# Router logits in the first outputs, and 42 mixed units held three times in one 126-row tile

### What is the reference?

```python
    c /= c.sum(1, keepdims=True) + 1e-09
    return (c @ slot_out).astype(np.float32)
...
    skip_score = x @ w_skip
    do_compute = skip_score > 0
    out = x.copy()
...
    logits = xc @ w_gate
    e_idx = np.argmax(logits, axis=1)
...
    for e in range(E):
        mask = e_idx == e
        if not mask.any():
            continue
        h = np.maximum(xc[mask] @ w1[e], 0.0)
        y[mask] = gate_w[mask, None] * (h @ w2[e])
    out[do_compute] = xc + y
```

### What was edited?

- The logits become the first 10 columns of a first output: so4 is ordered (logits, values), a first output writes 394 columns into its bank, at an offset of 10 columns per group, so that the logits of all 24 tiles stay in the banks 0 to 3. The 24 narrow products are gone. Routing is done once for all tiles, later in VectorE's order, and so are the count and the gate's sums (VectorE instead of GpSimd).
- Up to 42 mixed units in place of 64, held three times in 126 rows: the third copy goes with the low part of the weights, `wx3 = wx + nu * wx_hi`, with nu = -1 from row 84 on. A token tile's y is two products.
- ScalarE takes 15 first outputs in place of 20, VectorE 9 in place of 4. GpSimd adds the y of 10 tiles in place of 5 (u odd, below 20), VectorE 14 in place of 19.
- A group's tokens are interleaved over its four tiles, and the stores go out in 9 DMAs in place of 24.
- The bound by which a unit is called mixed has the factor 1.002 in place of 1.01. The first outputs stand between the parts of product_g, and a few waits and fillers are moved or dropped.

```diff
-    ITEMS = F // PICKS
+    UNITS = P // 3
+    ITEMS = (F + UNITS - 1) // UNITS
...
+    STORED = (2, 4, 8, 12, 16, 20, 22, 23, 24)
...
-        outv = out.rearrange("(u p) d -> p u d", p=P)
+        outv = out.rearrange("(g q t) d -> q g t d", q=P, t=GT)
...
-            return u not in (8, 13, 19, 22)
+            return u not in (1, 3, 5, 7, 9, 11, 13, 19, 21)
...
+        def output_ps(u):
+
+            at_col = u // GT * NR
+            return bank[u % GT][:, at_col:at_col + NR + DM]
+
+        logits_ps = ps[:, 0:GT, 0:GROUPS * NR].rearrange("p t (g r) -> p t g r", r=NR)
...
-            return u % GT == 2 and u < TILES - GT
+            return u % 2 == 1 and u < TILES - GT
...
+            for end_ in STORED:
+                sp.wait_ge(y_dve, sum(not by_pool(u) for u in range(end_)))
+                sp.wait_ge(y_pool, sum(by_pool(u) for u in range(end_)))
+                store(first, end_ - first)
+                first = end_
...
-            dve.tensor_scalar(reach_row[:], rad_all[:, 0:1].to_broadcast([1, P]), 1.01 * SLOTS * SLOTS, 1e-6,
+            dve.tensor_scalar(reach_row[:], rad_all[:, 0:1].to_broadcast([1, P]), 1.002 * SLOTS * SLOTS, 1e-6,
...
+            def shift_logits():
+                dve.wait_ge(x2_act, n_scalar)
+                link(dve.tensor_copy(logit[:].rearrange("p (g t) r -> p t g r", t=GT), logits_ps))
+                link(dve.tensor_reduce(rc[:], lg, AX, ALU.max))
+                dve.tensor_tensor(ra[:], lg, bcast(rc[:], 2, E), ALU.subtract).then_inc(route_shift, 1)
+
+            def choose_expert():
+                link(dve.tensor_tensor(rb[:], lg, bcast(rc[:], 2, E), ALU.is_equal))
+                link(dve.tensor_tensor(rb[:], rb[:], bcast(prio[:], 1, TILES), ALU.mult))
+                dve.tensor_scalar(rd[:], logit[:, :, E:E + 1].squeeze(2), 0.0, float(2 * E), ALU.is_le, ALU.mult)
+                link(dve.tensor_reduce(rc[:], rb[:], AX, ALU.max))
+                link(dve.tensor_tensor(rc[:], rc[:], rd[:], ALU.add))
+                dve.tensor_tensor(routed[:], rb[:], bcast(rc[:], 2, E), ALU.is_equal).then_inc(routed_ready, 1)
+
+            def gate_sums():
+                dve.wait_ge(route_exp, 1)
+                link(dve.tensor_reduce(rs1[:], ra[:], AX, ALU.add))
+                link(dve.tensor_scalar(rs1[:], rs1[:], EPS, None, ALU.add))
+                dve.reciprocal(rs1[:], rs1[:]).then_inc(gate_sum, 1)
...
             count_items(0, 0.0)
             low_of_g(0)
-            take_x2(by_vector[3])
+            shift_logits()
+            choose_expert()
             take_w_part(0)
             low_of_h(0, 0)
             low_of_m(0)
-            low_of_w(0)
+            gate_sums()
+            rows_of_w(0)
+            dve.wait_ge(count_done, 1)
+            dve.tensor_reduce(near[:], count_ps.rearrange("p (u e) -> p e u", e=E), AX, ALU.max).then_inc(near_ready, 1)
             low_of_h(1, 0)
...
-                pe.matmul(bank[u % 4][:, 0:DM], c4[:, u * P:(u + 1) * P], so4[:, 0:DM], start=True, stop=True).then_inc(x2_done, 1)
-
-            for u in range(TILES):
                 if u == (GROUPS - 1) * GT:
                     pe.wait_ge(c4_ready, GROUPS)
-                last = pe.matmul(rl_bank(u // RT)[:, u % RT * NR:(u % RT + RL_REP) * NR].rearrange("p (o r) -> p o r", r=NR), c4[:, u * P:(u + 1) * P],
-                                 bcast(so4[:, DM:DM + NR], 1, RL_REP), start=True, stop=True, skip_group_check=True)
...
+                pe.matmul(output_ps(u), c4[:, u * P:(u + 1) * P], so4[:], start=True, stop=True, skip_group_check=True).then_inc(x2_done, 1)
...
-                    pe.matmul(bank[t][:, 0:DM], h2[g % HB][:, cols], wx_hi[:], start=False, stop=False)
-                    if g == 0 and t == 0:
-                        pe.wait_ge(wx_lo_ready, n + 1)
-                    pe.matmul(bank[t][:, 0:DM], h2[g % HB][:, cols], wx_lo[:], start=False, stop=True).then_inc(y_made, 1)
+                        if g == 0:
+                            pe.wait_ge(wx3_ready, n + 1)
+                    pe.matmul(bank[t][:, 0:DM], h2[g % HB][:, cols], wx3[:], start=False, stop=True).then_inc(y_made, 1)
...
-            count(0)
-            first_outputs(U_EARLY, U_COUNT)
-            pe.wait_ge(near2_ready, 1)
-            count(1)
-            first_outputs(U_COUNT, 15)
-            product_g(0)
-            first_outputs(15, 17)
+            first_outputs(0, 11)
+            product_g(0, lambda k: first_outputs(11 + 2 * (k - 1), 11 + 2 * k) if k else None)
+            first_outputs(15, 18)
             columns_of_g(0)
-            first_outputs(17, 18)
+            first_outputs(18, 20)
             offsets(0)
             linear_part(0)
-            first_outputs(18, 22)
+            first_outputs(20, 22)
             picked_g(0, 0)
             picked_w(0, range(FH))
             first_outputs(22, TILES)
             columns_of_picked(0)
+            linear_rows(0)
             picked_w(0, range(FH, FT))
             pe.wait_ge(g4_ready, 1)
             hidden(0, 0)
-            linear_rows(0)
             picked_rows(0)
             hidden(1, 0)
             pe.wait_ge(m4_ready, 1)
-            hidden(2, 0)
+            pe.wait_ge(routed_ready, 1)
+            pe.matmul(count_ps, ones_col[:], routed[:].rearrange("p u e -> p (u e)"), start=True, stop=True).then_inc(count_done, 1)
```

More of the change, by code:

```diff
@@ L53, in build @@
     AHEAD_RAW = NRAW - 1
[L54 to L58, removed]
+    STORED = (2, 4, 8, 12, 16, 20, 22, 23, 24)
+    STORES = len(STORED)
+    SO_REP, KEEP = 12, 8
+    assert C == P and B == GE == REP == P // SLOTS and HALVES == 2 and FT == 2 * REP and SIDES == 2 and UNITS <= PICKS
     spot = [(nc.sbuf_base + 31) // 32 * 32]
@@ L84, in build @@
     mean_t = sb("mean_t", [P, KD])
+    nu = sb("nu", [P, 1])
     assert spot[0] <= lt_end, (spot[0], lt_end)
@@ L198, in build @@
     routed = sb("routed", [P, TILES, E])
-    near, near2 = sb("near", [1, E]), sb("near2", [1, E])
+    near = sb("near", [1, E])
+    logit = sb("logit", [P, TILES, NR])
     exp_any = sb("exp_any", [1, E])
@@ L383, in h1t_bank, with x2_ps @@
             return bank[(4 if G == 0 else 0) + k]
-        def rl_bank(h):
-            return bank[5 - h][:, 0:(RT + RL_REP - 1) * NR]
+        def x2_ps(u):
+            at_col = u // GT * NR + NR
+            return bank[u % GT][:, at_col:at_col + DM]
+        def output_ps(u):
+            at_col = u // GT * NR
+            return bank[u % GT][:, at_col:at_col + NR + DM]
+        logits_ps = ps[:, 0:GT, 0:GROUPS * NR].rearrange("p t (g r) -> p t g r", r=NR)
         so_t_ps = bank[5][:, 0:KD * SLOTS].rearrange("p (k s) -> p k s", s=SLOTS)
@@ L393, in build @@
         total_ps = bank[4][0:1, SMALL + 2 * FT:SMALL + 2 * FT + 1]
-        norms_ps = bank[5][:, NF - FT:NF]
+        norms_ps = bank[7][:, NF - FT:NF]
         gt_ps = bank[6][:, 0:FJ].rearrange("p (o s) -> p o s", s=SLOTS)
-        m_part_ps, m_ps = bank[5][:, 0:DM], bank[5][:, 0:DM]
+        m_part_ps, m_ps = bank[6][:, 0:DM], bank[6][:, 0:DM]
         g_part_ps = bank[7][:, FJ:FJ + GW]
-        w_part_ps, wx_ps = bank[6][:, 0:DM], bank[7][:, 0:DM]
+        w_part_ps, wx_ps = bank[5][:, 0:DM], bank[7][:, 0:DM]
+        count_ps = bank[6][0:1, 0:TILES * E]
         gx_ps = bank[7][:, 0:P]
@@ L402, in hidden_bank @@
         def hidden_bank(g):
-            return bank[(4, 6, 5, 7)[g % HB]]
+            return bank[4 + g % HB]
         def by_pool(u):
-            return u % GT == 2 and u < TILES - GT
+            return u % 2 == 1 and u < TILES - GT
         n_pool = sum(by_pool(u) for u in range(TILES))
@@ L599, in _ @@
             load_expert(load_first_expert(sp))
-            for u in range(TILES):
-                sp.wait_ge(*((y_pool, evacuated[u][1]) if by_pool(u) else evacuated[u]))
-                store(u, 1)
+            first = 0
+            for end_ in STORED:
[3 more added lines that the diff above has]
+                first = end_
             ni = routed_work(sp, expert, item)
-            sp.wait_ge(stored, fixed(ni * (16 * TILES)))
+            sp.wait_ge(stored, fixed((ni - 1) * (16 * TILES) + 16 * STORES))
             sp.sem_inc(finished, 1)
@@ L689, in _ @@
                 pool.wait_ge(sel_set, 4 + rep)
+            of_unit = same_side[:, 0:3 * UNITS].rearrange("p (i m) -> p i m", i=3)
             for side in range(SIDES):
-                last = pool.tensor_tensor(same_side[:], same_side[:], bcast(ident[:, side * PICKS:(side + 1) * PICKS], 1, SIDES), ALU.add).then_inc(sel_set, 1)
+                last = pool.tensor_tensor(of_unit, of_unit, bcast(ident[:, side * PICKS:side * PICKS + UNITS], 1, 3), ALU.add).then_inc(sel_set, 1)
                 pool.wait_ge(sel_set, 4 + REP + side)
+            pool.affine_select(out=nu[:], in_=nu[:], compare_op=ALU.is_ge, fill=0.0, base=-2 * UNITS,
+                               pattern=[[0, 1]], channel_multiplier=1)
             pool.affine_select(out=upper[:], in_=upper[:], compare_op=ALU.is_gt, fill=0.0, base=0,
```

(81 more changed lines are left out.)

55 lines of the change are left out of this document (21 added, 34 removed).

### What does the profiler show before the change?

The page is one execution under the profiler, slowest core; times in us unless marked ns, Lnnn a source line. Parts: engine busy times, 40 slices in busy tenths (PEclk is TensorE's granted clock), DMA queues, the critical chain, the costliest instruction groups (busy, mean ns, idle before and its releaser), DMA issues.

```text
span 212.2 us, 6686 instructions
## 1 busy us (share of the span) xinstructions
PE 197.4 (93%) x2592; PEld 145.6 (69%) x2593; DVE 152.5 (72%) x379; ACT 62.6 (30%) x145; POOL 86.5 (41%) x163
## 2 busy tenths in 40 slices
PE   6899989999999999999999999998999979999970
PEld 6887778888888888888877764434455744458770
DVE  2869998888879887988797643785470561769890
ACT  0311322232222222322322452142030482653510
POOL 2088878445544454564330300468430001121330
PEclk9999999999999999999999999999999999999998
DMA  4999999998886979599959999999400393002696
GB/s 131 264 253 240 290 276 300 254 283 250 232 284 196 305 195 293 155 307 283 299 177 397 424 353 426 432 429 425 185 3 0 119 335 142 2 0 74 243 365 218
DMA packets 22146, 52.18 MB, mean 246 GB/s; under 512 B 4832, under 2 KB 13536, under 8 KB 21088
## 3 DMA queue, kind: packets, MB, share of 16 engines
q1 hardware_dynamic: 18656, 46.48, 66.1%
q10 hardware_dynamic: 3456, 5.25, 9.2%
HBM read 46.99 MB, written 4.72 MB: 244 GB/s over the span
## 4 chain that ended last, share of the span: by engine, by line
PE 80%; DVE 6%; SPq 3%; issue 3%; DMA 3%; ACT 2%; DVEq 0%; ACTq 0%
PE ps L1452 11%; PE ps L1394 11%; PE ps L1475 6%; PE ps L1414 6%; PE ps L1603 5%; PE ps L1622 5%; PE ps L1483 5%; PE ps L1464 4%; PE ps L1428 4%; DMA raw<-rT 3%; PE ps L1493 2%; PE ps L1684 2%; SPq L478 2%; PE ps L1540 2%; PE ps L1794 2%
## 5 line engine op out<-in xcount | busy, mean ns | idle before, releaser
L640 POOL TENSOR_TENSOR kt<-raw,dec_k 128x512 f32<-128x512 f32 x23 | 36.8, 1600 | 38.5 <-PE ps L1394 24.6
L839 DVE TENSOR_TENSOR at<-ps,mask 128x1024 f32<-128x1024 f32 x24 | 29.2, 1218 | 1.0 <-PE ps L1394 1.0
L1157 ACT ACTIVATE xt<-ps 128x384 f32<-128x384 f32 x24 | 11.7, 491 | 61.3 <-PE ps L1483 43.3
L1394 PE MATMUL ps<-rt,kt 48*128 48x128 f32 x384 | 27.9, 284 | 1.4 <-DVE kt L858 0.7
L1394 PEld LDWEIGHTS ps<-rt,kt 48*128 48x128 f32 x384 | 23.4, 187 | 5.6 <-issue 3.3
L632 POOL TENSOR_TENSOR ks<-kn,dec_n 128x384 f32<-128x384 f32 x20 | 22.8, 1140 | 10.4 <-PE ps L1464 10.0
L1452 PE MATMUL ps<-at,vn 128*64 128x128 f32 x384 | 26.3, 279 | 0.0
L1452 PEld LDWEIGHTS ps<-at,vn 128*64 128x64 f32 x384 | 20.5, 136 | 4.7 <-issue 4.5
L1150 ACT ACTIVATE yt<-ps 128x512 f32<-128x512 f32 x24 | 14.4, 598 | 15.8 <-PE ps L1452 15.8
L820 DVE TENSOR_TENSOR rt<-raw,dec_r 128x512 f32<-128x512 f32 x24 | 17.2, 717 | 2.3 <-DMA raw<-rT 2.2
L842 DVE TENSOR_TENSOR rk<-raw 128x512 f32<-128x512 f32 x24 | 17.5, 730 | 0.3 <-PE ps L1428 0.3
(11 more groups left out here) (264 smaller groups left out, 337.7 us busy)
## 6 DMA issues: line engine op xcount, KB each, us to landing
w_first<-w1a SPq DMA_DIRECT2D x8, 768.0 KB, 6.7
w_first<-w2a SPq DMA_DIRECT2D x8, 768.0 KB, 6.6
a_slot<-w1a SPq DMA_DIRECT2D x4, 1536.0 KB, 15.1
x_slot<-w2a SPq DMA_DIRECT2D x3, 1536.0 KB, 14.2
out<-x SPq DMA_DIRECT2D x24, 192.0 KB, 2.3
kn<-k_nat SPq DMA_DIRECT2D x20, 192.0 KB, 5.5
vn<-v_nat SPq DMA_DIRECT2D x20, 192.0 KB, 6.0
raw<-kT ACTq DMA_DIRECT2D x20, 96.0 KB, 3.4
```

The lines of the kernel that those rows point to most:

```text
L640: pool.tensor_tensor(kt[b % 2][:], k_raw[b], dec_k[:], ALU.mult).then_inc(kt_ready, 1)
L839: dve.tensor_tensor(at[i][:], scores.rearrange("p (h c) -> p h c", c=C), bcast(mask[:], 1, H), ALU.mult).then_inc(at_ready, 1)
L1394: last = pe.matmul(scores[:, (h * PAIRS + q) * C:(h * PAIRS + q + 1) * C], kt[i][rows, q, :], rt[i][rows, q, :], start=True, stop=True, sk ...
```

### How fast was the old version?

| | |
|---|---|
| time, median of 3 runs | 215.18 us (214.3 to 215.44) |
| profiled execution: its own time | 213.94 us |
| profiled execution: span | 212.2 us |
| PE busy | 197.4 us (93%) |
| DVE busy | 152.5 us (72%) |
| POOL busy | 86.5 us (41%) |
| ACT busy | 62.6 us (30%) |
| HBM read, written | 46.99 MB, 4.72 MB |

### What did the forecast say?

The chain of waits in the last 45 us was to shorten: second products 1.5 us earlier, last sum near 202 us, then stores as next bound, ending near 205 instead of 209.9. 215.2 - 4.8 = 210.4 us, range 207.8 to 213.2.

### Faster or slower?

The edit cost 2.2% of the run time.

The changed kernel took 220.0 us (median of 4 runs, 219.29 to 222.74) against 215.07 us: a ratio of 1.0223, 95% interval 1.0169 to 1.0277. Timed again beside the kernel before in other rounds it took 219.37 us against 215.50 us: 1.0179, 1.0082 to 1.0277. It is 4 to 5 us slower, where 4.8 us less had been forecast. Ratios and intervals leave out executions that took over 1.5% longer than their kernel's shortest, here those of 222.74 and 223.18 us, without which the two medians are 219.44 and 218.78 us. In the profiles of the experiments with the shortened routing choice (e2) and with the first half alone (e4) the granted clock fell in the attention as well, so of these two only times counted from the first output are compared.

What follows compares the result with a forecast made beforehand.

Steps and rivals of the forecast that it cites:

- The narrow products come off the chain of waits with 2.6 us: After the first mixture's second layer: folding 24 narrow routing products into wide ones saves about 2.6 us.
- a wait for VectorE of 2.6 us: From 172.31 to 174.94 us TensorE only waits for the routing choice; the change removes this wait.
- The products that need the routed expert's weights start some 4 us earlier: Once the weights arrive, about 177.3 us: start at about 177.5 us instead of 181.4, at best.
- The routing block costs 3 us, the gate sums 0.8, and the last products start 1.5 us earlier: On VectorE before the picked rows: nine routing steps, then gate sums; net, second products start near 189.3 us.
- In the last stage a group takes about 2.04 us, set by GpSimd: Last stage, four tiles: 2.84 us before; now GpSimd needs 2.04 us and VectorE about 1.9.
- The last sum ends near 202 us, the stores near 205: At the end: last sum instead of 206.4 us, stores instead of 209.9, 4.72 MB taking 12.9 us.
- The rival: Over 42 mixed units force a second pass over all tiles, 15 us more, near 226 us; chance of slower 0.07.

Runs made afterwards that it cites:

- e2: The changed kernel with the routing choice as one VectorE operation in place of six, ties and skip score left out: 216.3 us, 1.0046 of before.
- e4: The changed kernel with the last stage's part undone (three products a tile, 64 places, five GpSimd sums, 24 stores): 220.93 us, 1.0242 of before.

### Why was the prediction wrong?

**The main cause.** The kernel took 220.0 us where it had taken 215.07. Of the 5.3 us between the two profiles, 2.3 lie ahead of the stage that was changed, and why is open (see below). The stage itself became 3.1 us longer instead of some 5 us shorter, for two reasons. The first and larger: the change puts the router's logits into the first outputs, so the routing can be done only when the last of them are there. Its nine VectorE operations then stand as one block (189.62 to 192.46 us) between the picked gates and the copy of the picked rows (w_part), and the gate sums stand on VectorE too (0.8 us), ahead of the operation that makes the weights wx3 of the last products. TensorE sits idle for 2.10 us until that copy comes, and the products of the last stage start 25.8 us after the first output instead of 23.5. With this half of the change alone, and the three products a tile left as they were, the kernel took 220.93 us, as much as the whole change, and 3.3 us more than before from the first output on. With the two products a tile alone that stretch grew by 0.3 us (216.83 us in time). With the routing of 20 of the 24 tiles moved to where VectorE idles, the changed kernel took 217.17 us against 218.78 us, and the last products started 2.2 us sooner: 1.3 us of that lie behind the picked gates, where the block had stood, and 0.9 us ahead of them, where in that run the clock did not fall. The second reason: of its third fewer products the last stage made 0.9 us, and the stores behind the last sum took 1.7 us longer, as the steps below show.

**The narrow products come off the chain of waits with 2.6 us, and a wait for VectorE of 2.6 us with them.** The work was as forecast. The wait was misread: VectorE's operations hold the chain of waits from 172.31 to 174.94 us, but TensorE still did first outputs beside them and stood idle for 1.40 us.

**The products that need the routed expert's weights start some 4 us earlier.** This step failed. The product with lin, the matrix of the units folded into m4, started 12.9 us after the first output, before the change 14.2 us: 1.3 us gained, lost again at once. In place of the 1.40 us TensorE now waited 0.65 us for VectorE's copies of first outputs, 0.43 us for the load of w1e, and 1.26 us for g_row, ahead of which ScalarE had three first outputs to copy (1.25 us). Then the granted clock fell. Windows of the kernel after (us: busy time of each engine, granted clock, DMA share, GB/s):

```profile
178.15:181.08 2.93, 1.67 (x14) 1.34 (x12) 0.17 (x2) 1.81 (x6) 0.00 (x0) 1.00 0.23 94
181.08:184.49 3.41, 3.41 (x25) 1.55 (x24) 2.73 (x11) 0.87 (x2) 0.61 (x1) 0.56 0.02 5
```

TensorE is busy 1.67 of 2.93 us in the first stretch; in the second the clock is mostly at 1.2 GHz in place of 2.4 (0.56 of full on average), and the product with lin takes 2.55 us on the chain of waits, where in the kernel before it took:

```profile
181.60 1.33 PE ps L1739 x13
```

That is 1.2 us, nearly the whole gain. The Trainium skill, TensorE: Matmul & The Clock Gate, What's actually happening, has the gate release on activity and throttle again when TensorE idles. The trace agrees in that the fall came behind waits, the longest of 1.26 us; but the kernel with the earlier routing had the same waits (busy 1.43 of 2.69 us there, the changed kernel's second profile 1.42 of 2.69) and kept the full clock. Last, ScalarE copied two first outputs ahead of g_hi. The operation that writes the picked gates started at 19.6 us, where it started at 19.5 before.

**The routing block costs 3 us, the gate sums 0.8, and the last products start 1.5 us earlier.** The sizes were right: 2.84 us and 0.81 us on the chain. The net was not, even by its own terms: 4 us gained less 3 and 0.8 leave 0.2 us, not 1.5. With nothing of the 4 us left, the last products came 2.3 us later.

**In the last stage a group takes about 2.04 us, set by GpSimd.** Failed. It took 2.7 us where it had taken 2.84. The late release of a bank had been seen, not what made it late: a ring, that is a loop of engines in which each waits for the next. ScalarE takes the relu of group g+3 before the scaled y of the group's odd tiles; that relu waits for TensorE to finish the whole group; and TensorE's next group waits for the bank of that scaled y. Relu 0.59 us, scaled y 0.57 us, the hidden product 0.25 us and six products of 0.18 us make 2.5 us, and with the latencies between them 2.7. Before, the wait came ahead of the third tile, with two tiles of three products behind it; now it comes ahead of the second, with three tiles of two products behind it: six either way. So the third product was taken out of TensorE's work and not out of the ring. With the relu moved behind both scaled y, GpSimd's ten sums ran without a gap and the kernel took 215.89 us, 1.6 us less from the first output on and the rest by an earlier end of the attention.

**The last sum ends near 202 us, the stores near 205.** They ended at 210.0 and near 215. The stores were expected to start near 191.5 us; the first was issued at 199.97, because it holds a tile of GpSimd's, which is done 4.4 us after the last stage's products start. 4.72 MB then had about 15 us. The last sum came 0.9 us sooner behind the start of the last products than before, but it was followed by 7.5 us, before by 5.8: it is now GpSimd's, of tile 19, the stores of tiles 16 to 23 wait for it in order, and 1.96 MB are moved behind it, before 1.33 MB. No run changed the order or the size of the stores alone, so how those 1.7 us divide stays open. The rate had been taken too low rather than too high: the stores of 768 KB ran at up to 427 GB/s, those of 192 KB before at 367. The Trainium skill, DMA: Bandwidth & Descriptors, Bandwidth, advises larger batches for a share nearer the peak; this trace goes the same way for stores.

**Over 42 mixed units would cost a second pass.** The rival did not come about: no second pass is in the trace.

**What the forecast did not have.** In the first pair of profiles 2.3 us of the 5.3 lie ahead of the first output, by the attention, the same code in both. In the other profiles in which the clock kept up in the attention it ended 0.6 to 1.8 us later than in the profile of before, and 1.5 us apart in two executions of the changed kernel. The profiled execution of before took 213.94 us, over 1 us less than its median, so part of this is its own good luck. VectorE's waits for late loads of raw don't account for it: 2.2 us before and 3.6 after the change, but 0.5 us with the two products alone, whose attention still ended 0.6 us later than before. What moves the attention's end, and whether a part belongs to the changed program, stays open.

### What carries over to other kernels?

Ahead of taking work off the busiest engine, follow one period of the loop around: which waits close it, and whether the work is taken from between them. Here a third of the last stage's products went, and the period went from 2.84 to 2.7 us, until ScalarE's order was changed and two of GpSimd's sums a group (1.95 us) set it. And when small work of another engine is gathered into one late block, ask what that engine does right behind it: TensorE's wait of 1.40 us that the change took out early came back later as one of 2.10 us, where nothing else could fill it. How long an engine waits is read from its own idle time and not from the length of another's piece on the chain of waits, which here was 2.6 us.

### What did the runs show of the hardware?

The granted clock fell to 1.2 GHz in the middle of the kernel, for about three microseconds, though TensorE never stood still for long: it had been busy 1.67 of 2.93 us, and its longest wait, for ScalarE, was 1.26 us. The changed kernel had this in both its profiles, and so had those with the logits alone, with ScalarE's other order and with the shortened routing choice. The kernel before, the two products alone and the earlier routing did not have it there. Why the kernel with the earlier routing, with the same waits ahead (busy 1.43 of 2.69 us), escaped it is not shown.

The same attention code ended up to 2.5 us apart over six profiles, with late loads in all of them. In the profiles with the shortened routing choice and with the logits alone it ended 3.7 and 5.3 us later than in the kernel before, and there the granted clock had fallen in the attention too (0.79 on average from 64 to 72 us, in the kernel before 1.00). A difference of two profiled spans is worth little here before it is cut at a common point.
